# Padding behind each step's weight blocks, so that step j's weights lie a further 32·j bytes from their old alignment

## The chip, the cores and the metric

The kernel runs on one core of one Trainium2 chip. The metric is the device time of one execution in microseconds (us). Most executions of this kernel agree within 0.3%.

The engines that matter are TensorE (PE in the profile, with its weight loads shown apart as PEld), VectorE (DVE), ScalarE (ACT), GpSimd (POOL) and the queue of SyncE (SP) that issues the DMAs.

## What is computed

Two sequences of 6080 tokens with 256 channels go through a gated recurrence, and all 12160 tokens then go through a two-layer network with a squared ReLU between the layers (d_ff is 2048):

```python
sig = 1.0 / (1.0 + np.exp(-f_logit))
f = lower_bound[None, None, :] + (1.0 - lower_bound[None, None, :]) * sig
i = 1.0 - f
for t in range(S):
    h = f[:, t] * h + i[:, t] * x[:, t]
    y[:, t] = h
# y as (12160, 256)
h = y @ w_in
r = np.maximum(h, 0.0)
out = (r * r) @ w_out
```

## The kernel before

**Tiles and steps.** Tokens are cut into tiles of 512 per batch row (N = 512), except the first tile of each of the two rows, which has 448. So there are 12 tiles per row, 24 in all: 22 wide ones and 2 narrow ones. The channels are C = 2 chunks of 128 partitions. d_ff is cut into STEPS = 16 blocks of 128. A step is one tile with one block j of d_ff: the first product (hidden = w_in block times y), then ReLU and square, then the second product (out += w_out block times g).

**Products in parts.** Every float32 factor is split into a rounded part and a rest, both of type float32r: `w_in_hi` and `w_in_lo`, `y_hi` and `y_lo`, `w_out_hi` and `w_out_lo`, `g_hi` and `g_lo`. A product is the sum of three matmuls (hi·hi, hi·lo, lo·hi) in PSUM. With two chunks that is 6 matmuls for the first product (L397) and 6 for the second (L413), 12 per step, 192 per tile. A matmul has a weight load (LDWEIGHTS) of 128 x 128 float32r elements, 512 bytes in each partition, and a moving operand of 512 (or 448) columns, 2048 (or 1792) bytes in each partition. Each matmul has its own weight load; none is reused.

**Order.** The order on each engine is written out by hand. `run` unrolls the steps of iteration 0, loops over iterations 1 to 10 and unrolls the last. On PE, `step` does `first_product` of step s and then `second_product` of step s - LAG (LAG = 3), so groups of 6 matmuls at L397 and L413 alternate. Meanwhile ACT does ReLU and square (L244, L249), DVE splits the square into `g_hi` and `g_lo` (L336, L338), and between these DVE and ACT do the gates and the recurrence of the next tile.

**Weights.** They are loaded and split once, at the start, in four pieces of 3, 4, 4 and 5 blocks (`CUTS`). `load_w_in` and `load_w_out` issue the DMAs (L162, L166), `round_w_in` and `round_w_out` on ACT write the hi parts (L229, L234), and `rest_of_w_in` and `rest_of_w_out` on DVE write the lo parts (L319, L325). Two pieces of w_in and one of w_out are done ahead of the steps, the rest in steps named by `SPLIT_W_IN` and `SPLIT_W_OUT`. On ACT, the opening order is gate of chunk 0, w_in piece 0, gate of chunk 1, w_in piece 1, w_out piece 0. On DVE, it is the recurrence of chunk 0 and chunk 1 (L276, L284, L294, L303, L304, L310), then w_in pieces 0 and 1, then w_out piece 0. `first_steps` on PE (L380) does the first product of the first three steps chunk by chunk, as soon as `y_hi` and `y_lo` of a chunk are there. Ahead of it are 14 matmuls on zeros (L429).

**Where the operands lie.** The tensors lie in SBUF one behind the other in the order in which they are declared. Each row of a partition is a multiple of 512 bytes from `x_in` to `result`, so all weight blocks and all moving operands start at the same position modulo 512 bytes (128). The tensor w_in is laid out as chunk, then step, w_out as step, then chunk:

```python
w_in_hi = sb("w_in_hi", [P, C, STEPS * P], F32R)       # weights w[:, c, j * P:(j + 1) * P]
w_out_hi = sb("w_out_hi", [P, STEPS, C * P], F32R)     # weights w[:, j, c * P:(c + 1) * P]
y_hi = sb("y_hi", [P, B, C, N], F32R)                  # moving v[:, b, c, 0:n]
g_hi = sb("g_hi", [P, GSLOTS, N], F32R)                # moving v[:, r % GSLOTS, 0:n]
```

Of the kernel before, what the change touches and what calls it, by code (L numbers as in the profile page):

```python
# [5 lines left out]
F32 = mybir.dt.float32  # L6
# [14 lines left out]
SPLIT_W_IN = {2: 2, 6: 3}  # L21
SPLIT_W_OUT = {1: 1, 4: 2, 8: 3}
WARM_UP = 14


def program(nc, x, f_logit, lower_bound, w_in, w_out, out):
    B, _, C, S = x.shape
    STEPS = w_in.shape[2] // P
    IT = -(-S // N)
    NARROW = S - (IT - 1) * N  # L30
    PER = B * STEPS
# [11 lines left out]
    with ExitStack() as ctx:  # L43
# [5 lines left out]

        x_in = sb("x_in", [P, B, C, N])  # L50
        f_in = sb("f_in", [P, B, C, N])
        w_in_raw = sb("w_in_raw", [P, C, STEPS * P])
        w_in_hi = sb("w_in_hi", [P, C, STEPS * P], F32R)
        w_in_lo = sb("w_in_lo", [P, C, STEPS * P], F32R)
        w_out_raw = sb("w_out_raw", [P, STEPS, C * P])
        w_out_hi = sb("w_out_hi", [P, STEPS, C * P], F32R)
        w_out_lo = sb("w_out_lo", [P, STEPS, C * P], F32R)
        gate = sb("gate", [P, C, N])
        forget = sb("forget", [P, C, N])
        neg_input = sb("neg_input", [P, C, N])  # L60
# [75 lines left out]
            t = s // STEPS + 1  # L136
            return None if end and t >= B else (it + t // B, t % B)

        def w_in_piece(q):
            return slice(CUTS[q] * P, CUTS[q + 1] * P)  # L140

        def w_out_piece(q):
            return slice(CUTS[q], CUTS[q + 1])

        @block.sync
        def _(sp):
# [12 lines left out]
                sp.dma_start(out[b, :, :, tokens(it)], result[:, b, :, 0:width(it)]).then_inc(stored[b], 16)  # L159

            def load_w_in(q):
                sp.dma_start(w_in_raw[:, :, w_in_piece(q)], w_in[:, :, w_in_piece(q)]  # L162
                             ).then_inc(w_in_loaded[q], 16)

            def load_w_out(q):
                sp.dma_start(w_out_raw[:, w_out_piece(q)], w_out[:, w_out_piece(q)]  # L166
                             ).then_inc(w_out_loaded[q], 16)

            def load_first(c):
# [36 lines left out]
        def _(act):  # L206
# [19 lines left out]

            def round_w_in(q):
                act.wait_ge(w_in_loaded[q], 16)
                nc.scalar.copy(w_in_hi[:, :, w_in_piece(q)], w_in_raw[:, :, w_in_piece(q)]  # L229
                               ).then_inc(w_in_hi_done, 1)  # L230

            def round_w_out(q):
                act.wait_ge(w_out_loaded[q], 16)
                nc.scalar.copy(w_out_hi[:, w_out_piece(q)], w_out_raw[:, w_out_piece(q)]  # L234
                               ).then_inc(w_out_hi_done, 1)

            def step(it, s, end):
# [31 lines left out]
        def _(dve):  # L269
# [44 lines left out]
                          for part in (forget_part, input_part, scan_part, y_hi_part, y_lo_part)]  # L314

            def rest_of_w_in(q):
                cols = w_in_piece(q)
                dve.wait_ge(w_in_hi_done, q + 1)
                nc.vector.tensor_tensor(w_in_lo[:, :, cols], w_in_raw[:, :, cols],  # L319
                                        w_in_hi[:, :, cols].bitcast(F32), ALU.subtract).then_inc(w_in_ready, 1)  # L320

            def rest_of_w_out(q):
                rows = w_out_piece(q)
                dve.wait_ge(w_out_hi_done, q + 1)
                nc.vector.tensor_tensor(w_out_lo[:, rows], w_out_raw[:, rows],  # L325
                                        w_out_hi[:, rows].bitcast(F32), ALU.subtract).then_inc(w_out_ready, 1)

            def step(it, s, end):
                if end and s >= PER:
# [37 lines left out]
        def _(pe):  # L367
            def first_steps():


                y_hi_there, y_lo_there = (y_hi_done, y_hi), (y_ready, y_lo)
                passes = [(w_in_hi, c, *there) for c in range(C) for there in (y_hi_there, y_lo_there)]
                passes += [(w_in_lo, c, *y_hi_there) for c in range(C)]
                pe.wait_ge(w_in_hi_done, 1)
                for m, (w, c, there, v) in enumerate(passes):
                    pe.wait_ge(there, c + 1)
                    if w is w_in_lo and c == 0:
                        pe.wait_ge(w_in_ready, 1)
                    for s in range(LAG):
                        mm = nc.tensor.matmul(hidden_ps[:, s, 0:NARROW], w[:, c, s * P:(s + 1) * P],  # L380
                                              v[:, 0, c, 0:NARROW], start=(m == 0), stop=(m == len(passes) - 1))
                        if m == len(passes) - 1:
                            mm.then_inc(hidden_done, 1)

            def first_product(it, s):

                now, b, j, n = place(it, s)
                opening = isinstance(it, int) and it == 0
                if opening and s < STEPS and j in CUTS:
                    pe.wait_ge(w_in_ready, CUTS.index(j) + 1)  # L390
                if not (opening and s < HBANKS):
                    pe.wait_ge(relu_done, it * PER + (s - HBANKS + 1))
                for c in range(C):
                    if j == 0:
                        pe.wait_ge(y_ready, C * (now * B + b) + (c + 1))
                    for w, v in ((w_in_hi, y_hi), (w_in_hi, y_lo), (w_in_lo, y_hi)):
                        mm = nc.tensor.matmul(hidden_ps[:, s % HBANKS, 0:n], w[:, c, j * P:(j + 1) * P],  # L397
                                              v[:, b, c, 0:n], start=(c == 0 and w is w_in_hi and v is y_hi),
                                              stop=(c == C - 1 and w is w_in_lo))
                mm.then_inc(hidden_done, 1)  # L400
# [60 lines left out]
```

## Time and profile before

| | |
|---|---|
| time, median of 2 runs | 1053.92 us (1053.55 and 1054.3) |
| profiled execution, own time | 1053.4 us |
| its span, first to last instruction | 1051.6 us, mean granted TensorE clock 0.998 |
| PE busy | 1043.5 us, 99% of the span, 4622 matmuls |
| PEld busy | 867.6 us, 83% |
| DVE busy | 590.7 us, 56% |
| ACT busy | 525.3 us, 50% |
| DMA | 41.75 MB, mean 40 GB/s |

The span is the stretch from the first to the last profiled instruction. The profiled execution's own time is 1.8 us more than its span. Matmuls overlap: one is busy for longer than the distance to the next one's start, so the pace of PE is read from start to start, not from the duration of one. The 4622 matmuls are 4608 of the kernel's (22 wide tiles and 2 narrow ones with 192 each, so 4224 with 512 columns and 384 with 448) and the 14 on zeros. A few per cent of records can be missing from a trace; here none is.

### The profile page before, as it was taken

Reading aid. Unit: us, or ns where it says so; the run is one execution under the profiler, and the core shown is the slowest. Engines: PE = TensorE matmul, PEld = TensorE weight load, DVE = VectorE, ACT = ScalarE, POOL = GpSimd, SP = SyncE. Lnnn points to the kernel's source line nnn. Section 1 sums busy time; section 2 is a strip of 40 time slices with the busy share of each in tenths; the row PEclk is TensorE's granted clock in tenths of the full one; section 3 lists DMA queues with packets and bytes.
Section 4 is the critical chain, followed back from the end, with each engine's and each line's share of the span. In section 5 each row is a group of like instructions: output and inputs, shape, how many; then the busy total and the mean of one; then the engine's idle time right before and its main releaser. Section 6 shows DMA issues by size and latency. Waiting matters only on the chain.

```text
span 1051.6 us, 13223 instructions
## 1 busy us (share of the span) xinstructions
PE 1043.5 (99%) x4622; PEld 867.6 (83%) x4622; DVE 590.7 (56%) x1067; ACT 525.3 (50%) x873; POOL 1.4 (0%) x6
## 2 busy tenths in 40 slices
PE   8999999999999999999999999999999999999998
PEld 5998888888888888888888888888888888888887
DVE  7765555645546556465564655646556455565533
ACT  5555454454554545455454454554545455454453
POOL 0000000000000000000000000000000000000000
PEclk9999999999999999999999999999999999999999
DMA  7110101101011010010110101101011010100000
GB/s 270 41 58 1 58 21 41 60 0 60 22 38 60 0 60 30 30 60 0 60 42 18 60 7 53 57 3 60 19 40 60 0 60 20 40 20 0 21 20 21
DMA packets 21343, 41.75 MB, mean 40 GB/s; under 512 B 1360, under 2 KB 3152, under 8 KB 21328
## 3 DMA queue, kind: packets, MB, share of 16 engines
q1 hardware_dynamic: 21296, 41.56, 11.4%
q8 instruction: 9, 0.15, 0.1%
q14 instruction: 6, 0.05, 0.0%
q0 software_dynamic: 32, 0.00, 0.0%
HBM read 29.10 MB, written 12.45 MB: 40 GB/s over the span
## 4 chain that ended last, share of the span: by engine, by line
PE 99%; DVE 1%; DMA 0%; issue 0%; ACT 0%; POOL 0%; POOLq 0%
PE out_ps L413 49%; PE hidden_ps L397 49%; PE hidden_ps L380 0%; DMA bound<-lower_bound_t 0%; DVE y L294 0%; DVE neg_input L284 0%; DVE forget L276 0%; DVE y_hi L304 0%; ACT result L225 0%; POOL zeros L363 0%; DVE state L303 0%; DVE middle L352 0%; DVE y_lo L310 0%; DVE slope L351 0%; POOLq L454 0%
## 5 line engine op out<-in xcount | busy, mean ns | idle before, releaser
L244 ACT ACTIVATE relu<-hidden_ps 128x512 f32<-128x512 f32 (+1 forms) x384 | 227.8, 593 | 498.3 <-PE hidden_ps L397 495.3
L336 DVE CAST g_hi<-square 128x512 fp32r<-128x512 f32 (+1 forms) x384 | 162.7, 424 | 436.0 <-ACT square L249 436.0
L413 PE MATMUL out_ps<-g_hi,w_out_hi 128*128 128x512 f32 (+1 forms) x768 | 297.3, 387 | 0.1
L413 PE MATMUL out_ps<-g_lo,w_out_hi 128*128 128x512 f32 (+1 forms) x768 | 297.2, 387 | 0.0
L413 PE MATMUL out_ps<-g_hi,w_out_lo 128*128 128x512 f32 (+1 forms) x768 | 297.2, 387 | 0.0
L397 PE MATMUL hidden_ps<-y_hi,w_in_hi 128*128 128x512 f32 (+1 forms) x762 | 295.3, 388 | 0.0
L397 PE MATMUL hidden_ps<-y_lo,w_in_hi 128*128 128x512 f32 (+1 forms) x762 | 295.2, 387 | 0.0
L397 PE MATMUL hidden_ps<-y_hi,w_in_lo 128*128 128x512 f32 (+1 forms) x762 | 295.1, 387 | 0.0
L338 DVE TENSOR_TENSOR g_lo<-square,g_hi 128x512 fp32r<-128x512 f32 (+1 forms) x384 | 263.8, 687 | 13.2
L249 ACT ACTIVATE square<-relu 128x512 f32<-128x512 f32 (+1 forms) x384 | 241.0, 628 | 14.4 <-DVE g_lo L338 0.5
L413 PEld LDWEIGHTS out_ps<-g_hi,w_out_hi 128*128 128x128 f32 x768 | 144.1, 188 | 29.0 <-issue 0.5
L413 PEld LDWEIGHTS out_ps<-g_lo,w_out_hi 128*128 128x128 f32 x768 | 144.2, 188 | 28.4
L413 PEld LDWEIGHTS out_ps<-g_hi,w_out_lo 128*128 128x128 f32 x768 | 144.2, 188 | 28.3
L397 PEld LDWEIGHTS hidden_ps<-y_hi,w_in_hi 128*128 128x128 f32 x762 | 143.3, 188 | 28.3
L397 PEld LDWEIGHTS hidden_ps<-y_hi,w_in_lo 128*128 128x128 f32 x762 | 143.1, 188 | 28.4
L397 PEld LDWEIGHTS hidden_ps<-y_lo,w_in_hi 128*128 128x128 f32 x762 | 143.1, 188 | 28.1
L294 DVE TENSOR_TENSOR_SCAN y<-forget,state,neg_input 128x512 f32<-128x512 f32 (+1 forms) x48 | 60.9, 1268 | 0.1
L310 DVE TENSOR_TENSOR y_lo<-y,y_hi 128x512 fp32r<-128x512 f32 (+1 forms) x48 | 32.6, 679 | 0.1
L284 DVE SCALAR_TENSOR_TENSOR neg_input<-forget,x_in 128x512 f32<-128x512 f32 (+1 forms) x48 | 32.6, 679 | 0.1
L215 ACT ACTIVATE gate<-f_in 128x512 f32<-128x512 f32 (+1 forms) x48 | 27.2, 612 | 1.4 <-DMA f_in<-f_logit_t 1.4
L225 ACT COPY result<-out_ps 128x512 f32<-128x512 f32 (+1 forms) x48 | 25.3, 578 | 3.6 <-PE out_ps L413 3.6
L276 DVE TENSOR_SCALAR forget<-gate,slope,middle 128x512 f32<-128x512 f32 (+1 forms) x48 | 25.9, 539 | 0.0
(24 smaller groups left out, 65.5 us busy)
## 6 DMA issues: line engine op xcount, KB each, us to landing
f_in<-f_logit_t SPq DMA_DIRECT2D x22, 512.0 KB, 4.1
x_in<-x_t SPq DMA_DIRECT2D x22, 512.0 KB, 4.8
out_t<-result SPq DMA_DIRECT2D x21, 512.0 KB, 3.1
w_in_raw<-w_in_t SPq DMA_DIRECT2D x2, 512.0 KB, 8.4
w_out_raw<-w_out_t SPq DMA_DIRECT2D x2, 512.0 KB, 9.1
out_t<-result SPq DMA_DIRECT2D x2, 448.0 KB, 2.9
w_in_raw<-w_in_t SPq DMA_DIRECT2D x1, 640.0 KB, 10.9
w_out_raw<-w_out_t SPq DMA_DIRECT2D x1, 640.0 KB, 11.9
```

The source lines that it names most:

```text
L215: nc.scalar.activation(gate[:, c, 0:n], f_in[:, b, c, 0:n], ACT.Tanh, scale=0.5).then_inc(gate_done, 1)
L225: nc.scalar.copy(result[:, b, c, 0:n], out_ps[:, b, c, 0:n]).then_inc(result_done, 1)
L244: nc.scalar.activation(relu[:, k, 0:n], hidden_ps[:, s % HBANKS, 0:n], ACT.Relu).then_inc(relu_done, 1)
L249: nc.scalar.square(square[:, k, 0:n], relu[:, k, 0:n]).then_inc(square_done, 1)
L276: nc.vector.tensor_scalar(forget[:, c, 0:n], gate[:, c, 0:n], slope[:, c:c + 1], middle[:, c:c + 1], ALU.mult, ALU.add).then_inc(forget_do ...
L284: nc.vector.scalar_tensor_tensor(neg_input[:, c, 0:n], forget[:, c, 0:n], 1.0, x_in[:, b, c, 0:n], ALU.subtract, ALU.mult).then_inc(neg_in ...
L294: nc.vector.tensor_tensor_scan(y[:, b, c, 0:n], forget[:, c, 0:n], neg_input[:, c, 0:n], state[:, b, c:c + 1], ALU.mult, ALU.subtract).the ...
L310: nc.vector.tensor_tensor(y_lo[:, b, c, 0:n], y[:, b, c, 0:n], y_hi[:, b, c, 0:n].bitcast(F32), ALU.subtract).then_inc(y_ready, 1)
L336: nc.vector.tensor_copy(g_hi[:, slot, 0:n], square[:, k, 0:n]).then_inc(g_hi_done, 1)
L338: nc.vector.tensor_tensor(g_lo[:, slot, 0:n], square[:, k, 0:n], g_hi[:, slot, 0:n].bitcast(F32), ALU.subtract).then_inc(g_ready, 1)
L397: mm = nc.tensor.matmul(hidden_ps[:, s % HBANKS, 0:n], w[:, c, j * P:(j + 1) * P], v[:, b, c, 0:n], start=(c == 0 and w is w_in_hi and v i ...
L413: mm = nc.tensor.matmul(out_ps[:, b, c, 0:n], w[:, j, c * P:(c + 1) * P], v[:, r % GSLOTS, 0:n], start=(j == 0 and w is w_out_hi and v is ...
```

## The change

PAD = 8 float32 elements (32 bytes) are put behind the two blocks of every step in the four split weight tensors. A step's row goes from 256 to 264 elements, 1056 bytes in place of 1024. So the weights of step j lie 32·j bytes further than a multiple of 512 from the moving operands. A padded tensor takes 16 · 1056 = 16896 bytes, which is 33 · 512, so that whatever is declared behind it stays at the same position modulo 512 bytes. To have both chunks of a step side by side, w_in is laid out as step, then chunk, in DRAM too (the host's rearrangement of the input). The unsplit weights are not padded.

```diff
+PAD = 8
-        w_in_raw = sb("w_in_raw", [P, C, STEPS * P])
-        w_in_hi = sb("w_in_hi", [P, C, STEPS * P], F32R)
-        w_in_lo = sb("w_in_lo", [P, C, STEPS * P], F32R)
+        w_in_raw = sb("w_in_raw", [P, STEPS, C, P])
+        w_in_hi = sb("w_in_hi", [P, STEPS, C * P + PAD], F32R)
+        w_in_lo = sb("w_in_lo", [P, STEPS, C * P + PAD], F32R)
         w_out_raw = sb("w_out_raw", [P, STEPS, C * P])
-        w_out_hi = sb("w_out_hi", [P, STEPS, C * P], F32R)
-        w_out_lo = sb("w_out_lo", [P, STEPS, C * P], F32R)
+        w_out_hi = sb("w_out_hi", [P, STEPS, C * P + PAD], F32R)
+        w_out_lo = sb("w_out_lo", [P, STEPS, C * P + PAD], F32R)
...
-                sp.dma_start(w_in_raw[:, :, w_in_piece(q)], w_in[:, :, w_in_piece(q)]
+                sp.dma_start(w_in_raw[:, w_piece(q)], w_in[:, w_piece(q)]
...
-                nc.scalar.copy(w_in_hi[:, :, w_in_piece(q)], w_in_raw[:, :, w_in_piece(q)]
+                nc.scalar.copy(w_in_hi[:, w_piece(q), 0:C * P], w_in_raw[:, w_piece(q)].rearrange("p s c k -> p s (c k)")
...
-                nc.scalar.copy(w_out_hi[:, w_out_piece(q)], w_out_raw[:, w_out_piece(q)]
+                nc.scalar.copy(w_out_hi[:, w_piece(q), 0:C * P], w_out_raw[:, w_piece(q)]
...
-                nc.vector.tensor_tensor(w_in_lo[:, :, cols], w_in_raw[:, :, cols],
-                                        w_in_hi[:, :, cols].bitcast(F32), ALU.subtract).then_inc(w_in_ready, 1)
+                nc.vector.tensor_tensor(w_in_lo[:, rows, 0:C * P], w_in_raw[:, rows].rearrange("p s c k -> p s (c k)"),
+                                        w_in_hi[:, rows, 0:C * P].bitcast(F32), ALU.subtract).then_inc(w_in_ready, 1)
...
-                        mm = nc.tensor.matmul(hidden_ps[:, s % HBANKS, 0:n], w[:, c, j * P:(j + 1) * P],
+                        mm = nc.tensor.matmul(hidden_ps[:, s % HBANKS, 0:n], w[:, j, c * P:(c + 1) * P],
...
-        "w_in_t": np.ascontiguousarray(moe_w_in.reshape(C, P, F).transpose(1, 0, 2)),
+        "w_in_t": np.ascontiguousarray(moe_w_in.reshape(C, P, F // P, P).transpose(1, 2, 0, 3)),
```

No instruction is added, removed or moved on any engine. What the splitting of the weights looks like on ACT changes in shape only. In the opening of ACT's program (w_in piece 0 and 1, w_out piece 0) these rows stand in before:

```order
L215 ACTIVATE gate<-f_in 128x448
L229 CAST w_in_hi<-w_in_raw 128x2x384
L215 ACTIVATE gate<-f_in 128x448
L229 CAST w_in_hi<-w_in_raw 128x2x512
L234 CAST w_out_hi<-w_out_raw 128x768
```

and these in the changed kernel, where every line number is one lower:

```order
L214 ACTIVATE gate<-f_in 128x448
L228 CAST w_in_hi<-w_in_raw 128x3x256
L214 ACTIVATE gate<-f_in 128x448
L228 CAST w_in_hi<-w_in_raw 128x4x256
L233 CAST w_out_hi<-w_out_raw 128x3x256
```

The order is the same; a cast writes as many stretches of 256 elements as the piece has steps, in place of two stretches (w_in) or one (w_out).

## Rows read from the trace of the kernel before

**Rows 1.** The page, chain that ended last: shares of the span by engine and line
```profile
PE 99%; DVE 1%; DMA 0%; issue 0%; ACT 0%; POOL 0%; POOLq 0%
```

**Rows 2.** The same chain by time: start us, length us, what, and how many
```profile
100.50 1.36 PE hidden_ps L397 x6
...
127.70 1.36 PE hidden_ps L397 x6
```

**Rows 3.** Windows: us, busy us of each engine (and instructions), PEclk, DMA share, GB/s
```profile
110.00:330.00 220.00, 220.00 (x973) 182.15 (x972) 123.40 (x223) 109.65 (x182) 0.00 (x0) 1.00 0.10 36
330.00:550.00 220.00, 220.00 (x972) 182.19 (x971) 123.46 (x224) 109.64 (x182) 0.00 (x0) 1.00 0.11 36
550.00:770.00 220.00, 220.00 (x972) 182.15 (x972) 124.09 (x223) 109.65 (x182) 0.00 (x0) 1.00 0.11 39
770.00:990.00 220.00, 220.00 (x973) 182.15 (x971) 123.26 (x225) 109.65 (x182) 0.00 (x0) 1.00 0.08 28
```

**Rows 4.** Timeline, a narrow tile: start us, length us, engine, line, operation, tiles
```profile
60.16 0.36 PE L413 MATMUL out_ps<-g_hi,w_out_lo 128*128 128x448 f32 x1
...
62.19 0.36 PE L413 MATMUL out_ps<-g_hi,w_out_hi 128*128 128x448 f32 x1
```

**Rows 5.** Timeline, before the clock rose; then PE alone by window (us, busy, PEclk)
```profile
15.86 0.57 PE L397 MATMUL hidden_ps<-y_hi,w_in_hi 128*128 128x448 f32 x1
16.23 0.57 PE L397 MATMUL hidden_ps<-y_lo,w_in_hi 128*128 128x448 f32 x1
16.60 0.42 PE L397 MATMUL hidden_ps<-y_hi,w_in_lo 128*128 128x448 f32 x1
...
13.50:15.90 2.40, 2.40 (x7) 0.50 1.05 402
```

**Rows 6.** The page, costliest groups: xcount | busy us, mean ns of one | idle before
```profile
L413 PEld LDWEIGHTS out_ps<-g_hi,w_out_hi 128*128 128x128 f32 x768 | 144.1, 188 | 29.0 <-issue 0.5
```

**Rows 7.** Timeline, a wide tile, a matmul and the weight load that starts with it
```profile
500.17 0.39 PE L397 MATMUL hidden_ps<-y_hi,w_in_hi 128*128 128x512 f32 x1
500.18 0.19 PEld L397 LDWEIGHTS hidden_ps<-y_lo,w_in_hi 128*128 128x128 f32 x1
```

**Rows 8.** Timeline of the opening, DVE and PE
```profile
8.00 0.38 DVE L304 CAST y_hi<-y 128x448 fp32r<-128x448 f32 x1
8.41 0.63 DVE L310 TENSOR_TENSOR y_lo<-y,y_hi 128x448 fp32r<-128x448 f32 x1
8.96 0.51 DVE L276 TENSOR_SCALAR forget<-gate,slope,middle 128x448 f32<-128x448 f32 x1
...
8.53 0.84 PE L380 MATMUL hidden_ps<-y_hi,w_in_hi 128*128 128x448 f32 x3 [1.48 <-DVE y_hi L304]
11.86 0.87 PE L380 MATMUL hidden_ps<-y_hi,w_in_hi 128*128 128x448 f32 x3 [1.88 <-DVE y_hi L304]
```

**Rows 9.** Timeline of the opening, ACT
```profile
7.12 0.83 ACT L229 CAST w_in_hi<-w_in_raw 128x768 fp32r<-128x768 f32 x1 [3.10 <-DMA w_in_raw<-w_in_t]
7.86 0.57 ACT L215 ACTIVATE gate<-f_in 128x448 f32<-128x448 f32 x1
```

**Rows 10.** Casts of w_in and w_out on ACT: duration ns min/median/max
```profile
L229 ACT CAST w_in_hi<-w_in_raw x4: 832/1039/1248, 7.1 to 26.4; 128x1024 fp32r<-128x1024 f32 x2, 128x768 fp32r<-128x768 f32 x1, 128x1280 fp32r<-128x1280 f32 x1
L234 ACT CAST w_out_hi<-w_out_raw x4: 837/1032/1250, 11.7 to 31.2; 128x1024 fp32r<-128x1024 f32 x2, 128x768 fp32r<-128x768 f32 x1, 128x1280 fp32r<-128x1280 f32 x1
```

**Rows 11.** Rests of w_in and w_out on DVE: duration ns min/median/max
```profile
L319 DVE TENSOR_TENSOR w_in_lo<-w_in_raw,w_in_hi x4: 954/1219/1483, 12.4 to 30.0; 128x1024 fp32r<-128x1024 f32 x2, 128x768 fp32r<-128x768 f32 x1, 128x1280 fp32r<-128x1280 f32 x1
L325 DVE TENSOR_TENSOR w_out_lo<-w_out_raw,w_out_hi x4: 954/1219/1486, 14.4 to 34.2; 128x1024 fp32r<-128x1024 f32 x2, 128x768 fp32r<-128x768 f32 x1, 128x1280 fp32r<-128x1280 f32 x1
```

**Rows 12.** DMA issues: out<-in, queue, count, KB each, us from issue to landing
```profile
w_in_raw<-w_in_t SPq DMA_DIRECT2D x1, 384.0 KB, 5.5
w_out_raw<-w_out_t SPq DMA_DIRECT2D x1, 384.0 KB, 7.5
```

More of the change, by code:

```diff
@@ L23 @@
 WARM_UP = 14
+PAD = 8
 def program(nc, x, f_logit, lower_bound, w_in, w_out, out):
     B, _, C, S = x.shape
-    STEPS = w_in.shape[2] // P
+    STEPS = w_in.shape[1]
     IT = -(-S // N)
@@ L137, in next_tile, with w_piece @@
             return None if end and t >= B else (it + t // B, t % B)
-        def w_in_piece(q):
-            return slice(CUTS[q] * P, CUTS[q + 1] * P)
-        def w_out_piece(q):
+        def w_piece(q):
             return slice(CUTS[q], CUTS[q + 1])
@@ L161, in load_w_in @@
             def load_w_in(q):
-                sp.dma_start(w_in_raw[:, :, w_in_piece(q)], w_in[:, :, w_in_piece(q)]
+                sp.dma_start(w_in_raw[:, w_piece(q)], w_in[:, w_piece(q)]
                              ).then_inc(w_in_loaded[q], 16)
             def load_w_out(q):
-                sp.dma_start(w_out_raw[:, w_out_piece(q)], w_out[:, w_out_piece(q)]
+                sp.dma_start(w_out_raw[:, w_piece(q)], w_out[:, w_piece(q)]
                              ).then_inc(w_out_loaded[q], 16)
@@ L316, in rest_of_w_in @@
             def rest_of_w_in(q):
-                cols = w_in_piece(q)
+                rows = w_piece(q)
                 dve.wait_ge(w_in_hi_done, q + 1)
-                nc.vector.tensor_tensor(w_in_lo[:, :, cols], w_in_raw[:, :, cols],
-                                        w_in_hi[:, :, cols].bitcast(F32), ALU.subtract).then_inc(w_in_ready, 1)
+                nc.vector.tensor_tensor(w_in_lo[:, rows, 0:C * P], w_in_raw[:, rows].rearrange("p s c k -> p s (c k)"),
+                                        w_in_hi[:, rows, 0:C * P].bitcast(F32), ALU.subtract).then_inc(w_in_ready, 1)
             def rest_of_w_out(q):
-                rows = w_out_piece(q)
+                rows = w_piece(q)
                 dve.wait_ge(w_out_hi_done, q + 1)
-                nc.vector.tensor_tensor(w_out_lo[:, rows], w_out_raw[:, rows],
-                                        w_out_hi[:, rows].bitcast(F32), ALU.subtract).then_inc(w_out_ready, 1)
+                nc.vector.tensor_tensor(w_out_lo[:, rows, 0:C * P], w_out_raw[:, rows],
+                                        w_out_hi[:, rows, 0:C * P].bitcast(F32), ALU.subtract).then_inc(w_out_ready, 1)
             def step(it, s, end):
@@ L379, in first_steps @@
                     for s in range(LAG):
-                        mm = nc.tensor.matmul(hidden_ps[:, s, 0:NARROW], w[:, c, s * P:(s + 1) * P],
+                        mm = nc.tensor.matmul(hidden_ps[:, s, 0:NARROW], w[:, s, c * P:(c + 1) * P],
                                               v[:, 0, c, 0:NARROW], start=(m == 0), stop=(m == len(passes) - 1))
```

## The prediction

> **What bounds the kernel now.** I read the chain that ended last first: 99% of it is PE [rows 1], so only the pace of the matmuls and the opening can move the time. I then read that pace, from start to start. In the chain by time, twenty groups of six matmuls lie between 100.50 and 127.70 us [rows 2]: 27.20 us / 120 = 226.67 ns for a matmul of 512 columns. The windows say that this holds everywhere: four stretches of 220 us contain 973, 972, 972 and 973 matmuls at a granted clock of 1.00 [rows 3], and 220 / 226.67 ns is 970.6, plus those cut by the edges. It is the same for w_in and w_out, hi and lo, and for all 16 steps; otherwise groups of six would not all show 1.36 us.
>
> 512 columns at 2.4 GHz (the upper level, which 1.00 is) take 213.33 ns. So each wide matmul costs 13.33 ns more than its columns. In a narrow tile, ten matmuls take 62.19 - 60.16 = 2.03 us [rows 4], 203.0 ns each against 186.67 ns for 448 columns: 16.3 ns more. At the lower level (granted clock 0.50) the same kind of matmul comes every 0.37 us, from 15.86 to 16.60 us [rows 5], and 448 / 1.2 GHz is 373 ns: nothing more. The surplus over all of the kernel is 4224 · 13.33 + 384 · 16.3 = 56.3 + 6.3 = 62.6 us, 13.6 ns on the average of 4608. It is the only thing in the steady part that this change can touch: addresses of weights matter to PE in no other way.
>
> The weight load is the other stream. One takes 188 ns [rows 6] and starts within 0.01 us of the preceding matmul's start [rows 7], so it is over 39 ns before the next wide matmul starts, and 15 ns before the next narrow one. It is covered now.
>
> **The change part by part.** *Matmuls and loads.* Their number, order, shapes and waits stay. New is where the 512 bytes of a weight row start: 32·j bytes past the old position modulo 512. The trace of before has every operand at one position modulo 512, so it holds no direct price, and I bound it from both sides. At best the surplus vanishes (-62.6 us). At worst it grows or the load comes out of its cover (rivals below). I take nothing, for three reasons.
>
> First, addresses that differ in multiples of 512 bytes already make no difference: 16 steps, four weight tensors and two kinds of moving operand all run at one pace [rows 2, 3]. If reads collide by address, the pattern repeats within 512 bytes.
>
> Second, within that pattern the two streams do not keep a fixed distance anyway. While a load reads its 512 bytes in at most 188 ns, the moving operand advances by 188 / 226.67 · 2048 = 1700 bytes. Their distance sweeps through some 1190 bytes, more than twice 512, whatever the start. A start that is shifted by 32 to 480 bytes changes when they meet in the pattern, hardly how often.
>
> Third, the surplus does not look like a collision in a shared memory. DVE is busy for 123 to 124 us, ACT for 110, and DMA for 0.08 to 0.11 of each window [rows 3], reading and writing the same memory at times that drift against PE, and the pace does not move by one matmul in 970.
>
> The Trainium skill speaks against the change too (page "SBUF — State Buffer", section "Who interferes with whom"): the moving operand and LDWEIGHTS have two independent read ports, and "PE and ACT never wait on anyone". By that rule the sum is zero as well; the windows agree as far as DVE, ACT and DMA go, and no row of before tests the two ports against each other. The same page (section "Specifications (TRN2)") gives lines of 16 bytes; by it a shift in multiples of 32 bytes never makes a row start within a line, and the two slower rivals below would cost nothing.
>
> *Splitting of the weights.* Casts and subtractions now write 3 to 5 stretches of 256 elements. What breaks cost can be read from before: w_in pieces in two stretches take 832 to 1248 ns on ACT, w_out pieces of the same sizes in one stretch 837 to 1250 [rows 10]; on DVE it is 954 to 1483 against 954 to 1486 [rows 11]. I take 0; should a stretch cost as much as the largest of these differences, 7 ns on the median, three more on each of some 5 opening instructions are 0.1 us.
>
> *DMA of w_in.* The first piece now arrives as one stretch of 3072 bytes per partition in place of two of 1536. It landed in 5.5 us [rows 12]. A piece of w_out of equal size, laid out that way already, took 7.5 us, but behind more traffic. If it landed 2.0 us later, the cast at 7.12 would move with it, and queued behind it on ACT is the gate of chunk 1 at 7.86 [rows 9], for which DVE waits with the forget of chunk 1 at 8.96. DVE's row before ends at 9.04, and the gate at 8.43, so some 0.5 us are covered and 1.5 us would reach the chain. Landing sooner gains nothing: PE's first matmul waits for y_hi, which ends at 8.38 [rows 8], and the cast is over at 7.95. Fewer and longer stretches should not be slower; I take 0, bounds 0 and +1.5 us.
>
> Sum: 0, with +0.1 and +1.5 as its upper ends. The profiled execution took 1053.4 us, 1.8 more than its span, and the median of the runs is 1053.9, 0.5 above it. **Forecast: 1053.9 us**, own range 1053 to 1055.5.
>
> **The rivals.** *B, faster: the equal alignment is what costs.* Weights and moving operands start at the same position modulo 512, and a surplus that is the same to the nanosecond in thousands of matmuls speaks for something locked, which a shift could unlock. That a narrow matmul, with fewer columns, pays more (16.3 against 13.33 ns) shows that the surplus depends on when the streams meet. Against it stand the three reasons above. If half of the steps were free of it, 62.6 / 2 = 31.3 us go: 1022.6 us. If all were, 991.3. It passes 2% (21.1 us) once a third of the surplus goes (21.1 / 62.6 = 0.34).
>
> The Trainium skill (page "TensorE: Matmul & The Clock Gate", section "Wait — 56ns, not 53.3ns?") has a fixed 2.5 ns per warm matmul, measured with bf16, so that only 10.8 of the 13.33 ns could go; by it B would give about 1003 us for all steps. No run here shows it: the matmuls on zeros are the only bf16 ones.
>
> *C, slightly slower: rows that start off a larger unit.* Before, every weight row starts at a multiple of 128 bytes. If weights are read in units of 128 bytes, a row takes 5 units in place of 4 in three of four steps. If each unit takes its share of the surplus from the moving stream (13.6 / 4 = 3.4 ns), that is 3.4 · 0.75 · 4608 = 11.8 us: 1065.7 us. For units of 64 bytes it is 1.7 · 0.5 · 4608 = 3.9 us: 1057.8.
>
> *D, slower: the same units lengthen the load itself.* With 5 units for 4 a load takes 188 · 5/4 = 235 ns and no longer fits under the matmul, because the next load but one starts only with the next matmul [rows 7]. A wide matmul then comes every 235 ns in three of four steps: 8.3 · 0.75 · 4224 = 26.3 us, a narrow one (235 - 203) · 0.75 · 384 = 9.2 us: 1089.4 us. It decides from a load of 227 ns on, 21% more than now; below that it is covered. Against it: much of a load's 188 ns must be latency that does not grow with the units.
>
> *The change does nothing that it says.* The padded tensors are multiples of 512 bytes, so that the moving operands keep their position and the shift is real. I give this no chance.
>
> **How the numbers follow.** No dependence on the address (A): 0.70, 1053.9 us. B: 0.16, around 1023, anything from 991 to 1053. C: 0.06, 1058 to 1066. D: 0.08, around 1089. About 2% (21.1 us, so 1032.8 and 1075.0) is what a measurement of this kernel can surely tell from no change. Of B, 0.14 lies beyond it and 0.02 within. So faster 0.14, same 0.70 + 0.06 + 0.02 = 0.78, slower 0.08. The range has to reach into B to hold 8 in 10: from 1022 (half of the steps free, the nearer half of B, 0.08) to 1067 (C), in all 0.84. It leaves out the rest of B and D.
>
> **What would show it.** Start to start of wide matmuls: 226.67 ns in every step (A); by step number it would differ under B, C and D, and since the shift is 32·j in step j, the timeline of one tile shows each of the 16 positions apart. Groups of six at 1.36 us in the chain, 972 or 973 matmuls in each of the four windows. LDWEIGHTS at 188 ns (A, B, C) or above 227 in some steps (D). The first matmul at 8.53 and the second chunk's at 11.86 us if the opening is as before. I am wrong if groups of some steps take less than 1.33 or more than 1.39 us.

## The result, and the profile of the changed kernel

The changed kernel takes 1077.54 us (median of 2 runs, 1077.15 and 1077.93) against 1053.92: 23.6 us more, a ratio of 1.0224 with a 95% interval of 1.018 to 1.0268. I had forecast no change, with a range up to 1067. So it is slower, well clear of the noise; whether by more than 2% these two runs leave open. One execution of the bfloat16 kernel e9 below ran at a granted clock of 0.75 and took 1311 us; it is left out of the figures there.

| | before | changed |
|---|---|---|
| median | 1053.92 us | 1077.54 us |
| span of the profiled execution | 1051.6 us | 1076.2 us |
| PE busy, matmuls | 1043.5 us, 4622 | 1067.7 us, 4622 |
| matmuls in a window of 220 us [rows 3] | 973, 972, 972, 973 | 950, 950, 950, 950 |
| six wide matmuls in the chain [rows 2] | 1.36 us | 1.37 to 1.40 us |
| LDWEIGHTS, mean [rows 6] | 188 ns | 188 ns |

The first view is the chain that ended last, by engine, on the page of the changed kernel:

```profile
PE 98%; DVE 1%; DMA 0%; issue 0%; ACT 0%; POOL 0%; POOLq 0%
```

PE is still the bound. The windows of the changed kernel have the columns of [rows 3]:

```profile
110.00:330.00 220.00, 220.00 (x950) 178.08 (x949) 120.39 (x217) 106.30 (x177) 0.00 (x0) 1.00 0.10 36
...
770.00:990.00 220.00, 220.00 (x950) 178.04 (x949) 120.38 (x217) 107.23 (x179) 0.00 (x0) 1.00 0.09 31
```

The clock is the same 1.00, PE is never idle, and yet 22 to 23 matmuls fewer fit into each window. The loss is an even one, in the pace. Part of the chain by time (start us, length us, what) shows how it is spread:

```profile
506.39 1.37 PE hidden_ps L396 x6
507.76 1.40 PE out_ps L412 x6
509.16 1.40 PE hidden_ps L396 x6
510.56 1.40 PE out_ps L412 x6
511.95 1.37 PE hidden_ps L396 x6
513.33 1.40 PE out_ps L412 x6
```

Every group shown is over 1.36 us, by different amounts. The costliest groups of the page show that the loads themselves did not get longer; they wait longer between each other (32.3 us of idle time before them in place of 29.0):

```profile
L412 PEld LDWEIGHTS out_ps<-g_hi,w_out_hi 128*128 128x128 f32 x768 | 144.3, 188 | 32.3 <-issue 0.2
```

To see the steps apart I took the start of every matmul from the trace and averaged the distance to the next start over the wide tiles 5 to 22 (18 tiles), for each place in a tile. The distances are given in cycles of 1.2 GHz (ns times 1.2), because they come out as whole numbers, within 0.2. A row is one step of PE: six matmuls of the first product of step s, then six of the second product of step s - 3. The changed kernel:

```
step  first product of s                          second product of s - 3                    mean ns
 0    277.1 271.9 271.9 272.2 271.9 283.9    278.2 284.8 277.0 278.2 284.9 278.1   231.26
 1    279.0 281.0 278.9 281.1 279.1 279.8    283.1 274.8 278.3 270.9 275.1 279.8   232.01
 4    288.9 279.1 277.0 277.9 274.1 276.0    282.0 276.9 275.1 282.0 277.9 282.0   232.56
 6    278.0 270.9 275.1 277.9 271.0 275.0    277.0 278.1 284.9 285.1 277.0 274.9   230.89
 8    276.9 272.1 272.0 271.9 272.1 284.0    277.9 285.1 277.0 277.9 285.1 277.9   231.24
12    289.0 278.9 277.0 278.1 273.9 276.0    282.0 277.1 274.9 282.0 278.1 282.0   232.57
```

In the kernel before, all of these are 272.0 (226.67 ns). Here step 8 repeats step 0, step 12 repeats step 4, and so on for all eight pairs: the pattern has a period of 8 steps, 8 · 32 = 256 bytes. The mean over all is 232.01 ns.

**Where the 24.6 us between the two spans are.** From the first wide matmul's start to the last matmul's start it is 960.9 us before and 983.5 us after: 22.6 us, which is 4224 · (232.01 - 226.67) ns. The narrow tiles hardly changed on the average: their steady matmuls come every 202.7 ns before and 202.9 ns after. The other 2.0 us lie in the opening. There the first matmul starts at 9.77 us in place of 8.53, because the small DMA of the bound landed later. The waits of the two kernels (who waited for what: us, times, longest), before and after, show it:

```profile
DVE slope L351 <- DMA bound<-lower_bound_t: 4.4, 1, 4.4
```

```profile
DVE slope L350 <- DMA bound<-lower_bound_t: 5.6, 1, 5.6
```

This DMA is not touched by the change. In the profiled executions of the kernels below the same wait is anywhere from 4.0 to 5.7 us (9.7 to 9.9 in e8, e13 and e14, where GpSimd fills tensors ahead of it), so I count it as a difference between executions. Another 0.6 us lies in the first 18 matmuls, which take 7.97 us in place of 7.33. In the changed trace the granted clock is 0.50 from 8.9 to 19.2 us, in the one before from 13.3 to 16.7. A window of PE alone (us, busy us, count, PEclk, DMA share, GB/s), before and after:

```profile
17.00:19.00 2.00, 1.89 (x10) 1.00 1.04 411
```

```profile
17.00:19.00 2.00, 2.00 (x7) 0.50 1.00 402
```

The clock rose at different times in the other traces too (between 14.7 and 18.2 us in e1, e2, e3, e5, e12 and e16), so this is not put down to the change either. The w_in piece, whose landing I had feared for, cost nothing: its cast starts at 7.45 us and gate 1 at 8.19 (timeline of ACT), and DVE came to the forget of chunk 1 only at 10.20:

```profile
7.45 0.83 ACT L228 CAST w_in_hi<-w_in_raw 128x768 fp32r<-128x768 f32 x1 [3.50 <-DMA w_in_raw<-w_in_t]
8.19 0.57 ACT L214 ACTIVATE gate<-f_in 128x448 f32<-128x448 f32 x1
...
10.20 0.51 DVE L275 TENSOR_SCALAR forget<-gate,slope,middle 128x448 f32<-128x448 f32 x1
```

### The profile page after: what moved, and what is told of

Read it like the earlier page. It is cut to its first block, busy times and chain, and to the rows that moved or that the text cites. A ratio compares the mean times of both kernels' runs of the same rounds, so it can differ in the third digit from the quotient of the medians.

```text
span 1076.2 us, 13223 instructions
## 1 busy us (share of the span) xinstructions
PE 1067.7 (99%) x4622; PEld 870.0 (81%) x4622; DVE 590.9 (55%) x1067; ACT 525.3 (49%) x873; POOL 1.4 (0%) x6
## 4 chain that ended last, share of the span: by engine, by line
PE 98%; DVE 1%; DMA 0%; issue 0%; ACT 0%; POOL 0%; POOLq 0%
PE out_ps L412 49%; PE hidden_ps L396 49%; DMA bound<-lower_bound_t 0%; PE hidden_ps L379 0%; DVE y L293 0%; DVE neg_input L283 0%; DVE forget L275 0%; DVE y_hi L303 0%; ACT result L224 0%; POOL zeros L362 0%; DVE state L302 0%; DVE middle L351 0%; DVE y_lo L309 0%; DVE slope L350 0%; POOLq L453 0%
## 5 line engine op out<-in xcount | busy, mean ns | idle before, releaser
L412 PE MATMUL out_ps<-g_hi,w_out_hi 128*128 128x512 f32 (+1 forms) x768 | 301.0, 392 | 0.0
L412 PE MATMUL out_ps<-g_hi,w_out_lo 128*128 128x512 f32 (+1 forms) x768 | 300.9, 392 | 0.0
L412 PE MATMUL out_ps<-g_lo,w_out_hi 128*128 128x512 f32 (+1 forms) x768 | 300.5, 391 | 0.0
L396 PE MATMUL hidden_ps<-y_hi,w_in_hi 128*128 128x512 f32 (+1 forms) x762 | 299.6, 393 | 0.0
L396 PE MATMUL hidden_ps<-y_hi,w_in_lo 128*128 128x512 f32 (+1 forms) x762 | 298.6, 392 | 0.0
L396 PE MATMUL hidden_ps<-y_lo,w_in_hi 128*128 128x512 f32 (+1 forms) x762 | 298.4, 392 | 0.0
L412 PEld LDWEIGHTS out_ps<-g_hi,w_out_hi 128*128 128x128 f32 x768 | 144.3, 188 | 32.3 <-issue 0.2
L412 PEld LDWEIGHTS out_ps<-g_lo,w_out_hi 128*128 128x128 f32 x768 | 144.3, 188 | 32.3
```

The source lines that it names most:

```text
L396: mm = nc.tensor.matmul(hidden_ps[:, s % HBANKS, 0:n], w[:, j, c * P:(c + 1) * P], v[:, b, c, 0:n], start=(c == 0 and w is w_in_hi and v i ...
L412: mm = nc.tensor.matmul(out_ps[:, b, c, 0:n], w[:, j, c * P:(c + 1) * P], v[:, r % GSLOTS, 0:n], start=(j == 0 and w is w_out_hi and v is ...
```

## The experiments

In all of them, "position" is where a weight block starts relative to the moving operand, modulo 256 bytes. The kernels are built from the changed one: PAD sets the elements behind a step's blocks, AT_IN and AT_OUT where in its row a step's blocks start. The code excerpts show the lines that matter; the same shift stands wherever these blocks are written or read. Runs without an interval are single executions; there the distances in the trace carry the argument.

### Is it the padding, and what of it?

`e1_layout_only`:

```diff
-PAD = 8
+PAD = 0
```

> The changed kernel with PAD = 0: w_in laid out as step, then chunk, in DRAM and SBUF, but no step shifted. Three theories of the lost 23.6 us. R (relative position): what counts is where the weight row starts relative to the moving operand, modulo 256 bytes; here it is the same as before, so 226.67 ns per wide matmul and 1054 us. U (unit): a weight row that does not start at a multiple of some unit of 64 or 128 bytes is dearer; here all start at multiples of 128, so 1054 us too. L (layout): the new order of w_in, not the padding, costs; then this stays near 1077 us with matmuls at 232 ns. If it is 1054, L is out.

Measured: 1054.73 us, a ratio to before of 1.0011 (1.0002 to 1.0021). All steps are at 226.7 ns. So it is not the new order of w_in but the padding that costs.

`e2_pad_256B`:

```diff
-PAD = 8
+PAD = 64
```

> PAD = 64: every step's blocks move by a further 256 bytes in place of 32. In the changed kernel's trace the pace of step j repeats from step j + 8 on, which is 256 bytes. R expects that a shift of a multiple of 256 bytes is no shift: 226.67 ns in every step, 1054 us. If the period is 512 bytes or the amount of padding as such costs, odd steps stay dear: 1060 to 1077 us.

Measured: 1053.36 us, 226.67 ns in every step, and 960.9 us from the first wide matmul to the last, to the nanosecond as before (960,912 ns in both). Eight times the padding costs nothing. So it is not the amount that costs; with the repetition after 8 steps above, its remainder modulo 256 bytes is what counts.

`e3_all_steps_32B`:

```diff
-PAD = 8
+PAD = 64
+AT_IN = 8
+AT_OUT = 8
-w_in_hi[:, w_piece(q), 0:C * P]
+w_in_hi[:, w_piece(q), AT_IN:AT_IN + C * P]
...
-w[:, j, c * P:(c + 1) * P]
+w[:, j, AT_IN + c * P:AT_IN + (c + 1) * P]
```

> All weight blocks lie at 32 bytes modulo 256 from the moving operands, in every step alike (PAD = 64, blocks start 32 bytes into their row). R expects the price of that one position in every matmul: in the changed kernel the first product of steps 1 and 9 came every 233 to 234 ns, so about 233 ns and 1054 + 4224 x 6.5 ns = 1081 us. U expects the same, 1070 to 1081 us. T (transitions): only a change of position from one load to the next costs, a constant one does not; then 226.67 ns and 1054 us.

Measured: 1083.51 us, ratio 1.0277 (1.0257 to 1.0298). Every step at 233.33 ns, in turns 278 and 282 cycles. Constant is dear too, dearer than the sweep; it is not the change from step to step that costs. Windows of PE alone (us, busy us, count, PEclk, DMA share, GB/s):

```profile
110.00:550.00 440.00, 440.00 (x1887) 1.00 0.10 36
```

`e5_both_32B` adds to e3 a spacer that moves the moving operands, and whatever is declared behind them, as well:

```diff
+        sb("spacer", [P, 8])
         y_hi = sb("y_hi", [P, B, C, N], F32R)
```

> As e3_all_steps_32B, with every weight block 32 bytes off, but a spacer of 32 bytes ahead of y_hi moves the moving operands by 32 bytes too. R (only the relative position counts) expects 226.67 ns and 1054 us, as before the change. U (a weight row's own start off a unit counts, whatever the moving operand does) expects 233.33 ns and 1083 us, as in e3.

Measured: 1054.65 us, ratio 1.0002 (0.999 to 1.0014), and again 960,912 ns for the wide part. The same windows:

```profile
110.00:550.00 440.00, 440.00 (x1943) 1.00 0.11 37
```

This decides it between R and U. The weights start as far off a unit of 64 or 128 bytes as in e3, and 56 matmuls more fit into the window. What counts is the relative position.

### What does each position cost?

`e4_sweep_matched` (PAD = 72, AT_OUT = 24):

> As the changed kernel, 32 bytes more per step (PAD = 72, 32 modulo 256), but the w_out blocks lie 96 bytes further, so that the second product of step s - 3, which alternates with the first product of step s, has the same shift as it: the position changes once in 12 matmuls, not twice. R expects that the 12 intervals of a step show the price of its one position, repeating after 8 steps: step 0 and 8 at 226.7, others 229 to 236, total 1070 to 1085 us. T expects about half of the loss, since there are half as many changes: 1054 + 12 = 1066 us, with the surplus only in the first interval or two of each step.

Measured: 1076.87 us. The 12 matmuls of a step now have one position:

```
position       first product of s                          second product of s - 3                    mean ns
  0 bytes  272.1 272.1 271.8 272.1 272.1 271.8    272.1 272.1 271.8 272.1 272.1 282.0   227.38
 32 bytes  276.9 275.1 282.0 277.8 282.0 278.1    282.0 278.1 282.0 277.8 282.0 275.1   232.56
 64 bytes  282.9 277.1 283.1 277.0 283.1 276.9    282.9 277.1 283.0 277.1 283.1 277.8   233.39
128 bytes  278.9 278.1 273.9 276.0 279.1 289.1    278.9 277.0 278.1 273.9 276.0 284.1   232.16
160 bytes  277.8 285.1 277.1 277.8 285.1 277.1    277.8 285.1 277.1 277.8 285.1 280.9   233.60
192 bytes  284.1 277.9 278.1 271.1 274.9 278.1    270.9 275.1 277.9 271.1 274.9 277.1   229.93
```

(96 bytes: 233.12 ns, 224 bytes: 232.84.) T is out: half as many changes, the same loss. In this sweep position 0 is the only one with a constant distance and the cheapest; nearly all others run through a small repeating pattern.

`e12_all_steps_192B` (PAD = 64, AT_IN = AT_OUT = 48) puts a number on the second cheapest:

> All weight blocks at 192 bytes modulo 256 from the moving operands, a second constant position. In the sweeps the steps at 192 bytes settle into a repeating 226, 229, 232 ns (271, 275, 278 cycles of 1.2 GHz, 824 in all, a multiple of 8). R expects that this goes on for ever when the position never changes: 824 / 3 = 274.7 cycles, 228.9 ns per wide matmul, and 1054 + 4224 x 2.2 ns = 1063 us, with a little for the narrow tiles. If a position's price depended on the positions before it for long, it would be elsewhere between 1054 and 1083 us.

Measured: 1061.45 us, ratio 1.0073 (1.0052 to 1.0095), and 228.89 ns per wide matmul in 271, 275, 278 cycles, as forecast to 0.1 ns. For the narrow tiles, with 448 columns, this position is better than position 0: every matmul takes 200.0 ns there in place of 202.7. The chain of e12 by time shows six of them in 1.20 us:

```profile
60.39 1.20 PE hidden_ps L398 x6
61.59 1.20 PE out_ps L414 x6
```

So which position is cheap depends on the number of columns as well. At 16 bytes (e16 below) a narrow matmul takes 206.7 ns, at 32 bytes (e3) 204.4.

`e7_sweep_16B` (PAD = 68, AT_OUT = 12) and `e15_sweep_4B` (PAD = 65, AT_OUT = 3, and 192 bytes behind each split weight tensor):

> The matched sweep of e4 at half the stride: 16 bytes more per step (PAD = 68, modulo 256), w_out blocks 48 bytes further. Even steps repeat positions that e4 has measured, odd ones lie 16 bytes between them. R with a granule of 32 bytes expects that a position 16 bytes off costs about what the 32-byte neighbours cost, 229 to 234 ns, and a total of 1070 to 1080 us. If some position between were better than 0, its steps would stand below 226.67 ns, and it would be worth a kernel of its own; I give that 1 in 5.

> The matched sweep with 4 bytes more per step, positions 0 to 72 bytes. In the 16-byte sweep a change from 0 to 16 bytes left the pace at 272 cycles, and 32 bytes gave 280. If only the 32-byte row counts that a read begins in, steps 0 to 7 (0 to 28 bytes) run at 226.67 ns and steps 8 to 15 at 233.3 ns, the total is about 1054 + 13 = 1067 us. If a position of a few bytes is a better one, its steps stand below 226.67 ns; I give that 1 in 6. If a start within a 16-byte line costs something, the steps that are no multiple of 4 stand above 226.67 ns from step 1 on.

Measured: 1076.02 and 1079.58 us. In the 16-byte sweep the step at 16 bytes went on with 272 cycles, coming from position 0. Position 240 got there too, and from a dear one: after 286, 279 and 275 cycles its matmuls came every 272. The chain of e7 by time, from the first product at 240 bytes through 0 to the second product at 16 bytes:

```profile
530.73 1.38 PE hidden_ps L398 x6
532.11 1.36 PE out_ps L414 x6
533.47 1.36 PE hidden_ps L398 x6
534.83 1.36 PE out_ps L414 x6
536.19 1.36 PE hidden_ps L398 x6
537.55 1.37 PE out_ps L414 x6
```

In the 4-byte sweep the steps from 12 to 28 bytes, which lie in the same 32 bytes as position 0, were all dear: 12 bytes 230.9 ns (in turns 283 and 269 cycles), 16 bytes 232.8, up to 234.7 at 28 bytes. So it is refuted that 32-byte rows decide. The positions 4 and 8 are not measured cleanly there: this sweep ends at 60 bytes and not at 256, so the second products of steps 0, 1 and 2 lie at 64, 68 and 72 bytes. The first products alone, entered from these, came every 232.6 ns at 4 bytes and 230.8 at 8. For the wide tiles nothing was cheaper than 272 cycles over a whole pattern, though single distances went down to 269.

`e16_all_steps_16B` (PAD = 64, AT_IN = AT_OUT = 4) asks which of the two the 16 bytes really are:

> All weight blocks 16 bytes off. If the pace is a function of the position alone, 272 cycles as in the 16-byte sweep (226.67 ns, 1054 us) or 280 as in the 4-byte sweep (233 ns, 1082 us), and then one of the sweeps contradicts it. If the position has two steady patterns and the way in decides, either may come, but it must be one of these two and stay for the whole run.

Measured: 1083.47 us, 233.33 ns for the whole run. So position 16 has a cheap pattern (272, only seen when it was entered from 0) and a dear one (280 on the average). A position's price is not a function of the position alone; what ran before it counts as well.

### One part alone

`e11_lo_only_sweep` leaves the hi weights at position 0 (rows of 320 elements) and sweeps only `w_in_lo` and `w_out_lo`:

> Only the lo weights are swept (32 bytes more per step, matched between the products), the hi weights stay at position 0. So in each group of three loads two are at 0 and one is off. If each load pays for its own position only, the loss is a third of e4's 23 us: 1054 + 8 = 1062 us, and only the interval with a lo load grows. If what counts is the time at which a load meets the moving stream, carried on from one matmul to the next, the intervals at hi loads grow as well and the loss is more than half of e4's, 1066 us or more.

Measured: 1074.23 us, 20.4 of e4's 23.0 us for a third of the loads. The intervals at hi loads grow as well (steps at 32 bytes: 279, 287, 274 cycles again and again). Time is carried from one matmul to the next.

`e17_w_in_alone` pads only the w_in tensors:

```diff
-        w_out_hi = sb("w_out_hi", [P, STEPS, C * P + PAD], F32R)
-        w_out_lo = sb("w_out_lo", [P, STEPS, C * P + PAD], F32R)
+        w_out_hi = sb("w_out_hi", [P, STEPS, C * P], F32R)
+        w_out_lo = sb("w_out_lo", [P, STEPS, C * P], F32R)
```

> The change on w_in_hi and w_in_lo alone; w_out is as before at position 0. If every load pays for its own position, half of the 23.6 us: 1054 + 12 = 1066 us, and second products at 226.67 ns. If the timing is carried from matmul to matmul, second products right behind a shifted first product pay too, but position 0 pulls the pace back to 272 cycles within a few matmuls; then 1066 to 1074 us.

Measured: 1071.89 us, 18 us over before, 230.69 ns on the average. Second products at position 0 come back to 272 after at most two matmuls in steps 0, 1, 3, 4 and 7, and not within all six in steps 2, 5 and 6.

### Is it the load that takes the time?

`e8_half_loads`, `e13_load_32_columns` and `e14_load_8_columns` load only the first 64, 32 or 8 columns of each block, all at position 0 (the other hidden and output channels are left out). The matmul then also fills only so many rows of its output, so these runs change two things at once. The edit of e14:

```diff
-PAD = 8
+COLS = 8
+PAD = 64
+AT_IN = 0
...
-nc.tensor.matmul(hidden_ps[:, s % HBANKS, 0:n], w[:, j, c * P:(c + 1) * P],
+nc.tensor.matmul(hidden_ps[0:COLS, s % HBANKS, 0:n], w[:, j, AT_IN + c * P:AT_IN + c * P + COLS],
```

> All positions 0, as before the change, but only the first 64 columns of each weight block are loaded (half of the hidden and output channels are left out; the rest is zero). The moving operands, and so the 213.33 ns of columns, stay. If the surplus of 13.33 ns is what the load takes from the moving stream, it halves with the load: 220.0 ns and 1054 - 28 = 1026 us. If it belongs to the moving stream alone or to each matmul, it stays: 226.67 ns and 1054 us.

> As e14 with 32 columns, a quarter of the load. L expects something between e14 and e8 (230.0 ns): a quarter of the overlap, 216 to 222 ns, 1008 to 1035 us. M expects 226 to 230 ns, as with half and with whole loads, 1050 us or more.

> As e8, but only 8 columns of each weight block are loaded, 32 bytes per partition (the other hidden and output channels are left out). Theory L (the surplus is made where load and moving stream overlap): with a load of 8 cycles in place of 128 the surplus falls to the 3 cycles that bf16 shows, 259 cycles, 215.8 ns, and 1053 - 4224 x 10.8 ns = 1006 us. Theory M (a float32r moving stream alone has this surplus, and the load only adds jitter to it): 226 ns or more, 1050 us or more.

| columns loaded | LDWEIGHTS | wide matmul | first wide to last matmul | time |
|---|---|---|---|---|
| 128 | 188 ns | 226.67 ns | 960.9 us | 1053.9 us |
| 64 | 134 to 135 ns | 230.00 ns | 975.0 us | 1073.1 us |
| 32 | 108 to 110 ns | 231.67 ns | 982.0 us | 1080.1 us |
| 8 | 88 to 90 ns | 231.11 ns | 979.6 us | 1076.5 us |

The times of the three short ones hold some 5.5 us more of opening: their first matmul starts at 13.9 to 14.1 us in place of 8.53, as GpSimd first fills `relu` and `result` with zeros. The pace is to be compared, not the time.

The costliest groups of e14 and its windows of PE:

```profile
L424 PEld LDWEIGHTS out_ps<-g_lo,w_out_hi 128*8 128x8 f32 x768 | 69.3, 90 | 109.2
...
110.00:550.00 440.00, 440.00 (x1905) 1.00 0.10 36
```

This was the greatest surprise. Taking away 15/16 of a load makes the matmuls slower. Neither forecast of e8 (220.0 or 226.67 ns) came. Theory L of e14 falls; M is nearer, but its 226 to 230 ns for e13 was too low too (231.67). With float32r a wide matmul takes 230 to 232 ns in all three short loads. So what wants explaining is less the 232 of the changed kernel than the 226.67 of the one before: a whole load at position 0 holds matmuls in a pattern that is better than most.

`e6_interleaved_sweep` interleaves the weights of the two chunks, so that a load reads every second element:

> The matched sweep of e4, but the weights of the two chunks are interleaved element by element, so that a load reads every second element: 128 elements over 1024 bytes in place of 512. Two theories of how relative position turns into time. V (equal speed): a load reads an element per 1.2 GHz cycle and the moving operand two columns, so with a stride of 8 bytes both advance by 8 bytes per cycle and keep their distance during a load; then positions should differ far more than in e4 (where they span 226.7 to 233.7), some steps near 213 to 216 ns and some far above 240. W (count of rows): a load costs the moving operand a fixed number of cycles per 32-byte row that it touches; it touches twice as many, so the surplus doubles in every step: 240 ns or more everywhere, 1110 us and up.

Measured: 1078.95 us; a load takes 195 ns in place of 188; steps at 229.8 to 233.8 ns, none near 215 and none at 240, and no position with the good pattern. Both V and W fail. The interleaving also puts the loads of chunk 1 4 bytes behind those of chunk 0, so that no step has all its loads at position 0. That the good pattern is missing may come from this as well as from the stride, and this run does not part the two.

### Is it float32r?

`e9_bf16` stores the eight split tensors as bfloat16; `e10_bf16_sweep` adds the sweep (PAD = 144, AT_OUT = 48, in elements of 2 bytes):

```diff
-        w_in_hi = sb("w_in_hi", [P, STEPS, C * P + PAD], F32R)
+        w_in_hi = sb("w_in_hi", [P, STEPS, C * P + PAD], BF16)
...
-        g_lo = sb("g_lo", [P, GSLOTS, N], F32R)
+        g_lo = sb("g_lo", [P, GSLOTS, N], BF16)
```

> The eight split tensors (weights, y, g) are bfloat16 in place of float32r, all positions 0. A load reads half of the bytes and so does the moving stream, and the number of matmuls stays. If the surplus is the price of two float32r streams out of one memory, it shrinks: 213.33 + 2.5 = 215.8 ns per wide matmul by the Trainium skill's figure for bf16 (page TensorE: Matmul & The Clock Gate, section Wait - 56ns, not 53.3ns?), about 1054 - 4224 x 10.8 ns = 1008 us, an estimate. If the surplus belongs to any matmul with its own load, it stays at 226.67 ns and 1054 us. The parts carry fewer bits than float32r's.

> e9 with the matched sweep of e4 (32 bytes more per step, modulo 256). If position matters only because float32r streams leave no slack, all 16 steps run at e9's pace and the time is e9's within 0.3%. If bf16 streams meet in the memory as well, the steps differ by some ns and the time is 5 to 20 us above e9's.

Measured: 1003.57 us (the middle one of three), ratio 0.9524 (0.9503 to 0.9544), and 1004.02 us with the sweep. The page's groups and the chain by time of e9:

```profile
L414 PEld LDWEIGHTS out_ps<-g_hi,w_out_lo 128*128 128x128 bf16 x768 | 75.1, 98 | 88.9
```

```profile
501.25 1.29 PE out_ps L414 x6
502.54 1.29 PE hidden_ps L398 x6
503.84 1.29 PE out_ps L414 x6
```

Six matmuls take 1.29 us. The distances are 259 cycles on the average (215 or 216 ns each), in e10 as well, at all eight positions. (The longer distances between some are missing records: a trace shows only 4520 of the 4608.) The Trainium skill's figure for bf16 (page "TensorE: Matmul & The Clock Gate", section "Wait — 56ns, not 53.3ns?": N / 2.4 + 2.5 ns) is 215.8 ns too. My estimate of 1008 us from it stood 4 us above the measured time; the narrow tiles gain as well, 189.2 ns in place of 202.7, which is 5 us. Both the surplus over 259 and the effect of the position belong to float32r. This kernel is 50 us faster than the one before, at the price of fewer bits in each part.

## Why the prediction was wrong

**What bounds the kernel** was right: only the pace counts, it was 226.67 ns, and the surplus over 213.33 is what the change touches.

**The opening** was right: neither the longer stretches of the w_in DMA nor the casts in stretches of 256 cost anything (casts 832 to 1246 ns after, against [rows 10]).

**The step that failed** is "I take nothing, for three reasons". The first reason (multiples of 512 make no difference, so a pattern repeats within 512 bytes) was right as a fact; the period is 256. The second was the wrong one: that the distance between the streams sweeps through the whole period anyway, so that a shift hardly changes how often they meet. It takes for granted that the cost is a count of meetings over a sweep, so that the start does not matter. e3 and e5 refute it as it stands: same sweep, another start, and 233.33 against 226.67 ns. e14 speaks against the count as well: with a load of 32 bytes there is little to meet, and a matmul takes 231.1 ns. What the runs showed in its place is that successive matmuls fall into a pattern. It depends on the relative start (e3, e5, e12), on what ran before (16 bytes in e7 and e16) and on the length of the load (e8, e13, e14). That the instants at which a load starts and ends against the moving stream tie these together is argued, not shown. The third reason (nothing that DVE, ACT and DMA do moves the pace) agrees with every run, where a step's pattern is the same in 18 tiles, and says that other engines do not matter; I stretched it to mean that addresses do not.

**The term that was mis-sized** is the cost of a wide matmul's lost alignment: taken as 0, measured as 232.01 - 226.67 = 5.34 ns, times 4224 = 22.6 us.

**What the profile had to say and I read past.** The narrow tiles had a surplus of 16.3 ns against 13.33 [rows 4], and their distances were not constant. I used this for rival B, as a sign that the surplus depends on when the streams meet. The other reading is that the narrow tiles were out of the good pattern and the wide ones in it. On the average of the sweep the narrow tiles then lost next to nothing (202.7 and 202.9 ns), because for them position 0 is a middling one, with better (200.0 ns at 192 bytes) and worse (206.7 ns at 16) on either side. From 16.3 alone the changed kernel would have come out at 1054 + 4224 · 2.97 ns = 1066.5 us, half of the loss but on the right side. A rival "the wide tiles leave a locked pattern" was in my hands, and I gave the slower side 0.08.

**The rivals.** B had the right mechanism in one half, that equal alignment locks the streams, and the wrong sign: the lock is what kept the surplus small. C and D (units of 64 or 128 bytes) are refuted by e5, where rows off such a unit cost nothing, and D also by the load, which stays at 188 ns. D's sign was right for a wrong reason. The rule of the Trainium skill that speaks against the change (page "SBUF — State Buffer", section "Who interferes with whom": PE has two independent read ports and never waits on anyone) does not hold here between PE's two streams for float32r: e3 and e5 differ in where the moving operands start, and by 6.67 ns per matmul. Whether they meet at a port or behind it no run shows. For bf16 e10 agrees with the rule.

**What stays open.** That a whole load at position 0 gives the better pattern is shown; why it does is not. One regularity stands in all float32r traces, for the wide tiles: where a pattern repeats within a step, its sum in cycles is a multiple of 8 (272; 278 + 282 = 560; 271 + 275 + 278 = 824; 277 + 278 + 285 = 840; six distances of e8, 1656). It does not stand for bfloat16, with its 259. Something with a period of 8 cycles of 1.2 GHz seems to be kept up with. In 8 such cycles a load reads some 8 elements, 32 bytes (an estimate from the 0.83 ns per column of e8, below). That memory access goes by turns would fit that, and also the indifference to other engines, but it is only argued here.

## What to carry to other kernels

Where the chain is all PE, measure matmuls from start to start and compare with columns / 2.4 GHz: a surplus that is constant to the nanosecond is a pattern, and can be a lucky one; look for a stretch of the same kernel (here the narrow tiles) that is out of it before you disturb it. With float32r and moving operands of 512 columns, keep weight rows and moving rows at the same address modulo 256 bytes; paddings and small tensors ahead of them are enough to lose 2 to 3%. With another number of columns measure the position anew: 448 columns ran best at 192 bytes. With bf16 the position (in steps of 32 bytes) did not matter, and splitting into bf16 parts, where its bits are enough, takes 5% off the same number of matmuls.

## What the runs showed of the hardware that I had not expected

- The pace of float32r matmuls depends on the weight row's address relative to the moving row's, modulo 256 bytes. Held constant over a run, 512 columns take 226.67 ns at 0, 228.89 at 192 bytes and 233.33 at 16 and at 32; 448 columns take 202.7, 200.0, 206.7 and 204.4 ns at 0, 192, 16 and 32.
- What ran before counts too: at 16 bytes wide matmuls come every 226.67 ns when entered from 0 (e7) and every 233.33 ns in e16.
- A shorter load, with as many fewer output rows, does not help a float32r matmul of 512 columns: 226.67, 230.00, 231.67 and 231.11 ns with 128, 64, 32 and 8 columns.
- A load of 128 float32r columns takes 188 ns, 64 take 135, 32 take 110: about 0.8 ns per column, near one per cycle of 1.2 GHz, on a fixed part of some 80 ns (an estimate from these three). In bf16 128 columns take 98 ns.
- Distances between the starts of wide matmuls come out as whole cycles of 1.2 GHz, within 0.2, and their patterns are the same in 18 tiles, whatever DVE, ACT and the DMAs do.
